# Transposes of a step in one place after the values, lower half beside upper half, with a lag of four steps instead of five

## The diff under test

`LAG` goes from 5 to 4 and `SUM_LAG` from 2 to 1. On TensorE a step is now scores, `values`, and then all transposes of the step in one function: the n-th transpose of the upper rows stands beside the n-th of the lower rows, with the third bank's blocks early in the upper order and last in the lower order. ScalarE copies the finished outputs (`keep_x`) ahead of the transposed bank 0.

```diff
--- before.py
+++ after.py
@@ -53,8 +53,8 @@
 
 
 
-    LAG = 5
-    SUM_LAG = 2
+    LAG = 4
+    SUM_LAG = 1
     VISITS = [[(0, 2), (2, 4), (4, 6), (6, 8), (8, 9)], [(0, 3), (3, 5), (5, 7), (7, 9)]]
     K_AT = [1, 2, 4]
     Q_AT = [3, 5, 7]
@@ -531,57 +531,85 @@
                 if 0 <= step - 1 - LAG < N_TILES:
                     wait_kept(pe, step - 1 - LAG, 2)
 
-            def turn_halves(r):
-
-                pe.wait_ge(p_ready, r + 1)
-                for j in range(2):
-                    if r == 0:
-                        prep_read(pe, "queries", 2)
-                    else:
-                        wait_kept(pe, r - 1, j)
-                for t in range(TB):
-                    for j in range(2):
-                        rows = slice(j * HALF, (j + 1) * HALF)
-                        last = pe.transpose(ring[j][:, t * HALF:(t + 1) * HALF],
-                                            probs[r % N_P][rows, t * PART:(t + 1) * PART], ident[rows, rows])
-                        if t == TB - 1:
-                            last.then_inc(turned[j], 1)
-
-            def third_bank(step, half):
+            def turn(step):
+
 
 
                 kind, i = prep_of(step)
                 r = step - LAG
-                rows = slice(half * HALF, (half + 1) * HALF)
-                last = None
-                if not kind and not 0 <= r < N_TILES:
+                tile = 0 <= r < N_TILES
+                if not kind and not tile:
                     return
-                if half == 0:
-                    wait_third_bank(step)
+                p, j = divmod(i, 3)
+                operands = k_raw if kind == "keys" else q_sum
+                if kind and j == 0:
+                    if kind == "keys":
+                        pe.wait_ge(k_loaded, 128 * (p + 1))
+                    else:
+                        pe.wait_ge(q_summed, p + 1)
+                if tile:
+                    pe.wait_ge(p_ready, r + 1)
+                    for half in range(2):
+                        if r == 0:
+                            prep_read(pe, "queries", 2)
+                        else:
+                            wait_kept(pe, r - 1, half)
+                wait_third_bank(step)
+
+                def block(half, t):
+                    rows = slice(half * HALF, (half + 1) * HALF)
+                    return pe.transpose(ring[half][:, t * HALF:(t + 1) * HALF],
+                                        probs[r % N_P][rows, t * PART:(t + 1) * PART], ident[rows, rows])
+
+                def last_block(half):
+                    rows = slice(half * HALF, (half + 1) * HALF)
+                    return pe.transpose(ring[2][:, half * HALF:(half + 1) * HALF],
+                                        probs[r % N_P][rows, TB * PART:KB * PART], ident[rows, rows])
+
+                def operand(half, n):
+                    rows = slice(half * HALF, (half + 1) * HALF)
+                    c0 = (n + 1) * PART + half * HALF
+                    return pe.transpose(ring[2][:, c0:c0 + HALF], operands[rows, 3 * j + n].rearrange("p a d -> p (a d)"),
+                                        ident[rows, rows])
+
+                upper, lower = [0, 1, 2, 3, 4, 5, 6, 7], [0, 1, 2, 3, 4, 5, 6, 7]
+                if not tile:
+                    upper, lower = [9, 10, 11], [None, None, None, 9, 10, 11]
+                elif kind:
+                    upper, lower = [0, 8, 9, 10, 11, 1, 2, 3, 4, 5, 6, 7], lower + [9, 10, 11, 8]
                 else:
-                    pe.wait_ge(upper_done, 1 + sum(prep_of(n)[0] is not None or 0 <= n - LAG < N_TILES
-                                                   for n in range(step)))
-                if kind:
-                    p, j = divmod(i, 3)
-                    src = k_raw if kind == "keys" else q_sum
-                    if j == 0 and half == 0:
-                        if kind == "keys":
-                            pe.wait_ge(k_loaded, 128 * (p + 1))
+                    upper, lower = [0, 8, 1, 2, 3, 4, 5, 6, 7], lower + [8]
+                for n in range(len(lower)):
+                    if n < len(upper):
+                        t = upper[n]
+                        if t < TB:
+                            last = block(0, t)
+                        elif t == TB:
+                            last = last_block(0)
                         else:
-                            pe.wait_ge(q_summed, p + 1)
-                    for n in range(3):
-                        c0 = (n + 1) * PART + half * HALF
-                        last = pe.transpose(ring[2][:, c0:c0 + HALF], src[rows, 3 * j + n].rearrange("p a d -> p (a d)"),
-                                            ident[rows, rows])
-                    if half == 1:
+                            last = operand(0, t - KB)
+                        if t == TB - 1:
+                            last.then_inc(turned[0], 1)
+                        if t == (KB + 2 if kind else TB):
+                            last.then_inc(upper_done, 1)
+                    t = lower[n]
+                    if t is None:
+                        continue
+                    if t == (KB if kind else TB):
+                        pe.wait_ge(upper_done, 1 + sum(prep_of(m)[0] is not None or 0 <= m - LAG < N_TILES
+                                                       for m in range(step)))
+                    if t < TB:
+                        last = block(1, t)
+                    elif t == TB:
+                        last = last_block(1)
+                    else:
+                        last = operand(1, t - KB)
+                    if t == TB - 1:
+                        last.then_inc(turned[1], 1)
+                    if t == TB:
+                        last.then_inc(turned[2], 1)
+                    if t == KB + 2:
                         last.then_inc(kp_full if kind == "keys" else qp_full, 1)
-                if 0 <= r < N_TILES:
-                    last = pe.transpose(ring[2][:, half * HALF:(half + 1) * HALF],
-                                        probs[r % N_P][rows, TB * PART:KB * PART], ident[rows, rows])
-                    if half == 1:
-                        last.then_inc(turned[2], 1)
-                if half == 0:
-                    last.then_inc(upper_done, 1)
 
             def values(u, j):
 
@@ -654,15 +682,11 @@
                 turn_queries(i)
 
             for step in range(STEPS):
-                if step:
-                    third_bank(step - 1, 1)
                 if step < N_TILES:
                     scores(step)
-                if 0 <= step - LAG < N_TILES:
-                    turn_halves(step - LAG)
-                third_bank(step, 0)
                 for u, j in visits(step):
                     values(u, j)
+                turn(step)
                 if step in HIDDEN_AT:
                     hidden(HIDDEN_AT.index(step))
             pe.wait_ge(x_done, UNITS)
@@ -774,13 +798,13 @@
                 if step < N_TILES:
                     exps(step, 0)
                     exps(step, 1)
+                for u, j in visits(step):
+                    if j == len(VISITS[u % 2]) - 1:
+                        keep_x(u)
                 if 0 <= step - LAG < N_TILES:
                     keep_turned(step - LAG, 0)
                 if step < N_TILES:
                     shrinks(step)
-                for u, j in visits(step):
-                    if j == len(VISITS[u % 2]) - 1:
-                        keep_x(u)
                 if step == MISH_AT:
                     mish(0)
 
```

## The computation

```python
def _attn_ref(q, k, v):                       # (4, 8, 1152, 64) each, float32
    q_pool = q.reshape(B, H, S // 2, 2, D).mean(axis=3)
    scores = scale * np.matmul(q_pool, k.transpose(0, 1, 3, 2))
    scores = scores - np.max(scores, axis=-1, keepdims=True)
    attn = np.exp(scores)
    attn = attn / (np.sum(attn, axis=-1, keepdims=True) + 1e-09)
    return np.matmul(attn, v)

def _moe_ref(x, w_in, w_out):                 # x (2304, 512), w_in (512, 2048), w_out (2048, 512)
    h = x @ w_in
    sp = np.where(h > 20.0, h, np.log1p(np.exp(np.minimum(h, 20.0))))
    return (h * np.tanh(sp)) @ w_out

def reference(q, k, v, w_in, w_out):
    o = _attn_ref(q, k, v)
    x = o.transpose(0, 2, 1, 3).reshape(B * S, H * D)     # S is 576 here
    return _moe_ref(x, w_in, w_out)
```

## The kernel as it stood

| | |
|---|---|
| time, median of 3 runs | 884.63 us (884.62 to 885.64) |
| the profiled execution's own time, and its span | 884.63 us, 882.4 us |
| busy in the span: TensorE (PE) | 860.6 us, 98% |
| ScalarE (ACT), VectorE (DVE), GpSimd (POOL) | 467.6, 452.1, 397.2 us |
| granted TensorE clock, mean | 0.997 of full |
| TensorE busy in 150 to 250 us, 250 to 350 us, 350 to 450 us | 99.29, 99.04, 98.61 us |
| GpSimd busy in the same stretches | 87.89, 85.71, 85.07 us |
| ScalarE busy in the same stretches | 85.72, 85.56, 86.84 us |
| chain that ended last | PE 85%, ACT 6%, POOL 3%, DVE 3% |

### Its profile

The page is one execution under the profiler, slowest core; times in us unless marked ns, Lnnn a source line. Parts: engine busy times, 40 slices in busy tenths (PEclk is TensorE's granted clock), DMA queues, the critical chain, the costliest instruction groups (busy, mean ns, idle before and its releaser), DMA issues.

```text
span 882.4 us, 19307 instructions
## 1 busy us (share of the span) xinstructions
PE 860.6 (98%) x7406; PEld 650.4 (74%) x7406; DVE 452.1 (51%) x976; ACT 467.6 (53%) x1245; POOL 397.2 (45%) x484
## 2 busy tenths in 40 slices
PE   5999999999999999999999999999999999999998
PEld 3667766776676766666666688888888888888996
DVE  2777777787777777888784333311121112111210
ACT  3888888888888888888894421220012001200121
POOL 1889888898889888988885000000000000000000
PEclk9999999999999999999999999999999999999999
DMA  7812231323222231222010500010001000100011
GB/s 155 255 51 75 63 83 29 82 56 81 48 64 69 69 82 29 73 65 56 1 29 1 191 1 1 0 49 1 1 0 48 1 1 0 48 1 1 1 48 24
DMA packets 92315, 42.66 MB, mean 48 GB/s; under 512 B 77633, under 2 KB 83777, under 8 KB 92225
## 3 DMA queue, kind: packets, MB, share of 16 engines
q1 hardware_dynamic: 90576, 40.55, 17.1%
q10 hardware_dynamic: 1648, 0.89, 0.4%
HBM read 36.70 MB, written 4.72 MB: 47 GB/s over the span
## 4 chain that ended last, share of the span: by engine, by line
PE 85%; ACT 6%; POOL 3%; DVE 3%; issue 2%; DMA 0%; ACTq 0%; POOLq 0%
PE o_ps L598 15%; PE s_ps L518 13%; PE s_ps L622 8%; PE s_ps L623 7%; PE s_ps L624 7%; PE ring L545 6%; PE ring L644 5%; PE ring L643 5%; PE ring L645 5%; PE ring L574 3%; ACT probs L694 3%; POOL probs L464 3%; PE ring L579 2%; DVE neg_max L807 2%; PE o_ps L643 2%; PE o_ps L644 2%
## 5 line engine op out<-in xcount | busy, mean ns | idle before, releaser
L464 POOL TENSOR_TENSOR probs<-probs,factor 128x1152 f32<-128x1152 f32 x144 | 303.4, 2107 | 11.3
L807 DVE TENSOR_REDUCE neg_max<-s_ps 128x1 f32<-128x576 f32 x288 | 205.3, 752 | 95.5 <-PE s_ps L518 93.8
L694 ACT ACTIVATE probs<-s_ps,neg_max 128x576 f32<-128x576 f32 x288 | 211.3, 741 | 58.3 <-DVE neg_max L807 57.4
L518 PE MATMUL s_ps<-kT,qT 64*128 64x288 f32 (+1 forms) x1280 | 202.0, 432 | 4.0 <-ACT probs L694 3.4
L598 PE MATMUL o_ps<-pT,v 128*64 128x320 f32 (+1 forms) x1152 | 170.8, 418 | 0.4 <-ACT xT L716 0.4
L749 ACT ACTIVATE t_sb<-s_ps 128x1024 f32<-128x1024 f32 x36 | 36.9, 1026 | 252.9 <-PE s_ps L624 252.9
L858 DVE CAST g_hi<-t_sb 128x1024 fp32r<-128x1024 f32 x36 | 25.0, 694 | 264.0 <-PE ring L645 261.8
L710 ACT ACTIVATE pT<-ring 128x512 f32<-128x512 f32 (+1 forms) x288 | 127.3, 442 | 21.1 <-PE ring L579 20.3
L518 PEld LDWEIGHTS s_ps<-kT,qT 64*128 64x128 f32 (+1 forms) x1280 | 115.2, 180 | 26.9 <-ACT probs L694 14.2
L545 PEld LDWEIGHTS ring<-ident,probs 64*128 64x128 f32 x2304 | 108.5, 139 | 18.5 <-issue 14.8
L622 PE MATMUL s_ps<-x_hi,w_in_hi 128*128 128x512 f32 (+1 forms) x320 | 118.1, 369 | 0.6 <-ACT xT L719 0.6
(11 more groups left out here) (56 smaller groups left out, 942.3 us busy)
## 6 DMA issues: line engine op xcount, KB each, us to landing
v<-in_v_dram SPq DMA_DIRECT2D x32, 288.0 KB, 4.0
q_raw<-in_q_dram SPq DMA_DIRECT2D x15, 512.0 KB, 4.0
k_raw<-in_k_dram SPq DMA_DIRECT2D x62, 80.0 KB, 2.5
w_in_raw<-in_moe_w_in_dram SPq DMA_DIRECT2D x8, 512.0 KB, 8.4
w_out_raw<-in_moe_w_out_dram SPq DMA_DIRECT2D x8, 512.0 KB, 5.2
out_dram<-o_sb SPq DMA_DIRECT2D x16, 256.0 KB, 2.3
k_raw<-in_k_dram SPq DMA_DIRECT2D x62, 64.0 KB, 2.5
q_tail<-in_q_dram SPq DMA_DIRECT2D x30, 32.0 KB, 3.8
```

The source lines that it names most:

```text
L464: pool.tensor_tensor(pieces, pieces, by, ALU.mult).then_inc(p_ready, 1)
L518: last = pe.matmul(dst, qT[p % 2][rows, q_cols(g, n)], kT[p % 2][rows, k_cols(g, half, j)], start=True, stop=True)
L694: act.activation(probs[r % N_P][:].rearrange("p (a c) -> p a c", a=2)[:, :, j * PW:(j + 1) * PW], scores_of(j), ACT.Exp, bias=neg_max[:, r ...
L807: dve.reduce_max(neg_max[:, r % N_S, j:j + 1], scores_of(j), axis=AX.XY, negate=True).then_inc(max_done, 1)
```

## Expected

TensorE, busy about 99% in the attention, was taken to set the pace: 884.6 - 7 (unpaired block) - 1 (one step less of filling) gives about 877 us, range 866 to 887; faster by over 0.2% at 0.70.

## On the chip

New time over old: 0.997, so close to no change.

The changed kernel takes 882.49 us (median of 8 runs, 880.87 to 883.31) against 884.68 us before. The ratio is 0.997, with a 95% interval of 0.9959 to 0.9981: faster by 0.3%, or 2.2 us between the medians, where 7.6 us were forecast.

A forecast was written before the change was run, and what follows sets the result against it.

The forecast's parts named there:

- TensorE sets the pace, and only the standing of its matmuls beside each other can change: Attention: TensorE busy about 99% of each 100 us, multiplications unchanged, so only their placement beside each other can change.
- 0.05 us of a step for the block without a partner: Seam between values and scores: an unpaired lower block goes, saving an estimated 0.05 us times 144 steps, 7 us.
- A pair of blocks was put at 0.06 us: Transposes on TensorE: thirteen paired blocks start within 0.5 us, so a pair costs about 0.06 us.
- A switch from full-height to half-height matmuls stays: TensorE: most of the lone block's 0.20 us is this turn, which stays, now in front of the transposes.
- One step less of filling, 1 us: Pipeline filling: one step less, such a step lasting 2.5 us with TensorE working about half, saves another 1 us.
- Both constants moved by one, so GpSimd keeps its distance: Sums one step earlier and lag of four leave GpSimd, busy for 86%, the same distance as before.
- strongest way to the slower side: Later copy and sum waiting for GpSimd delay next maxima, exponentials and TensorE's scores; 0.05 us a step gives 891 us.

## Afterwards

### Why the prediction was right in direction and wrong in size

The prediction was 877 us; the kernel took 882.49 us against 884.68 before. The main cause of the small gain is one wait near the start: the sums of a tile were moved from two steps to one step behind its scores, and so VectorE, which has the next maxima behind the sum in its queue, stopped for 4.37 us behind GpSimd, which was waiting for a load of queries that stood behind 4 MB of weights. With that one load issued ahead of the weights and nothing else touched, the changed kernel took 876.99 us (ratio to the kernel before 0.9899 instead of 0.997), and tiles 8 to 17, the nine steps concerned, took 28.7 us instead of 34.7 (28.6 before).

The measured time lies inside the stated 866 to 887 us, and the direction was right, but by a small margin: the stretches in which the change gains add up to 9.9 us (7.0 in the undisturbed steps, 2.9 at the end), those in which it loses to 9.2 us (6.2 near the start, 1.6 and 1.4 from tile 107 on). The start itself was 1.3 us shorter, which is about the spread of that stretch between three kernels that do the same there (37.3, 38.0 and 38.5 us, all with the load moved).

**"TensorE sets the pace, and only the standing of its matmuls beside each other can change": right in the main for the undisturbed steps.** With the new order alone, nine steps took 27.81 us against 28.55; with the two constants alone in the old order they took 28.47. The order saves 0.08 us of a step. But something else did change too: in the kernel before, TensorE waited 0.24 us in every nine steps for ScalarE's copy of the keys out of the third bank, 2.4 us in ninety steps; with the new order that wait is gone, and with the old order and the new constants a like one is still there (2.4 us). The prediction had no term for it.

**"0.05 us of a step for the block without a partner": the steps gained 0.08 us each.** Over the ninety undisturbed steps that is 7.0 us, as much as had been forecast for all 144. If the vanished wait is counted in full, 4.6 us are left, 0.05 us of a step, so the estimate met its size; as it was made from one block in one kind of step, that is partly luck. The step with keys that it was read from won nothing (2.98 us before, 3.01 us after). The gain lies in other steps of the nine, and a sum over a whole period of nine steps was what had to be compared. Which seam gives how much was not separated by a run. A pair of blocks was put at 0.06 us from thirteen blocks that start within 0.5 us; that row gives 0.08 us a pair, while a full group of sixteen in the same timeline gives 0.06 us. The sum does not hang on it.

**"A switch from full-height to half-height matmuls stays": right.** The first weight load of the transposes after the values has an idle time of 0.38 to 0.49 us before it, once a step in nearly all the undisturbed steps of both kernels. The Trainium skill, TensorEngine Tiling (Array Packing), Key Properties, says that a change of tiling mode drains the engine; the gap in the trace agrees with a drain, and no run here took the switch away.

**"One step less of filling, 1 us": the right sort of gain in the wrong place.** At the front no saving stands out from the spread. The stretch behind the last tile's maxima fell from 414.5 to 411.6 us, and it did so in every kernel with a lag of four (411.6 to 412.4) and in none with a lag of five (414.5 and 414.7). The lag is worth 2 to 3 us at the end of the pipeline.

**"Both constants moved by one, so GpSimd keeps its distance": this step failed.** It looked at one edge, from GpSimd's multiplication to the transposes. For that edge it holds: with a lag of four and the sums left two steps behind, the transposes waited for the multiplication after every sum of queries, nine steps took 28.60 us, and the kernel 886.52 us. But the sum has an edge in front as well, from GpSimd's `row_sum` to VectorE, and that one became a step shorter. GpSimd also came to its sum of the third pair's queries a step earlier, at 36.48 instead of 39.61 us, ahead of the load that landed at 40.24 us. The constants alone, in the old order, made the kernel slower (890.49 us, ratio 1.0054), with a stop of 5.36 us at that edge. The prediction's strongest way to the slower side had named this wait, but priced it as a little in each step, 0.05 us; it was 4.4 us once, where GpSimd itself waited for data.

**The clock made the stop dearer.** Behind the stop the mean granted clock was 0.80 in the stretch from 45 to 60 us, and a group of scores took 2.29 us instead of 1.2: the lower level, 1.2 GHz, behind 4.24 us in which TensorE had nothing to do. The step behind the stop took 5.46 us instead of 3.01. With the load moved the clock is 1.00 there. Stop and low clock together are 6.7 us (4.24 and 2.45) on TensorE; the nine steps took 6.2 us more than in the kernel before, which had short waits of its own there. The Trainium skill, TensorE: Matmul & The Clock Gate, Part 1, has the clock halve for an idle engine; the rows agree.

**What the prediction did not look at: tiles 107 to 134.** There the order's gain (2.1 us for 27 steps) did not arrive and 1.6 us were lost besides. Twelve pieces of `w_in` are split there, each with a subtraction on VectorE. The profile before had the sign of it: three of these subtractions, 0.41 us otherwise, took 1.5 to 1.7 us. In the changed kernel VectorE copies the transposed bank at the end of the step instead of at two thirds of it, so a subtraction of up to 2.22 us, which it reaches behind that copy, falls straight on the next maxima; TensorE's only four waits between matmuls from 355 to 440 us (1.12, 1.49, 0.67 and 0.59 us, 3.9 us together) each stand behind one of the four long subtractions (1.91, 2.22, 1.26 and 1.17 us). With the subtractions given to GpSimd, behind its own multiplication, and the load moved, TensorE had no such wait, the stretch took 84.4 us instead of 90.1 and the kernel 871.5 us. The loss does not belong to the late copy alone: with the two constants alone in the old order the stretch took 90.9 us, with the order alone 89.4, against 88.5 before, so either part of the change brings it. Moving the pieces to steps in which ScalarE has less to do brought nothing (877.78 us). The run that moved the subtractions took their 0.41 us off VectorE as well as the overlap, so the part of the 5.7 us beyond the 3.9 us of waits is not told apart.

**Still open:** tiles 134 to 143 take 27.9 us in the changed kernel and 26.5 before. With the new order and the old constants it is 28.4 us, with the constants alone 27.0, so most of it belongs to the order; no run shows why. Nor does a run show why the new order has no wait for the copy of the keys.

### What to carry to other kernels

When a lag in a pipeline is shortened, list both edges of every operation that it moves, the one to its consumer and the one from its producer, and ask of each engine in front of the short edge what is the longest thing that it may ever wait for: an in-order engine passes a single late load on to all that is queued behind it. Price a reordering over a whole period of the schedule, and look separately at the start, the end, and every stretch with guest work in it; a gain in the regular steps makes the slack of the other engines smaller there.

### What the runs showed of the hardware

A VectorE subtraction with two inputs in SBUF (128x256, float32) takes 0.41 us alone and, in the changed kernel, up to 2.22 us when it starts while GpSimd is in a 2.11 us multiplication of tiles in SBUF: three that did so ended 0.28 us after GpSimd's instruction. GpSimd's small 0.20 us product, next in its queue, took 0.38 us behind each of these three. The Trainium skill, SBUF — State Buffer, in the section on SBUF's two separate sides, describes this as an exclusive lock on a shared pair of ports that the later engine waits for; the rows agree, also in that VectorE's copies from PSUM kept their 0.69 us (0.68 to 0.69 for all 144) beside the same multiplications. On GpSimd itself the same subtraction took 0.73 us, and the kernel was faster (ratio to the kernel before 0.984, against 0.9899 with the load moved alone).
